# Two chunks to a block: the order of TensorE's work, and six load buffers, in a fused time-mix and mixture-of-experts kernel

### Which function is being tuned?

```python
for t in range(S):
    kt, vt, rt = (k[:, :, t], v[:, :, t], r[:, :, t])
    cur = np.einsum('bhd,bhe->bhde', u[None] * kt, vt)
    y[:, :, t] = np.einsum('bhd,bhde->bhe', rt, state + cur)
    state = w[None, :, :, None] * state + np.einsum('bhd,bhe->bhde', kt, vt)
...
for e in range(E):
    h = np.maximum(x @ w1[e], 0.0)
    out += p[:, e:e + 1] * (h @ w2[e])
...
h = x @ w_in
g = np.where(h > 0.0, h, alpha * (np.exp(np.minimum(h, 0.0)) - 1.0))
return (g @ w_out).astype(np.float32)
```

### What was edited?

TensorE now goes unit by unit. In one turn it does the two steps of the expert's layers in one block (both layers' products), and then the quarter-array work of the whole unit in one block: both updates of the next unit, both transposes, both outputs, then both scores of the next unit. The steps begin at unit 4 instead of the tenth chunk. The state's new term moves from the scores' banks to the output's bank, so that an update waits for the unit before to be taken out of that bank. VectorE and ScalarE follow the same order. The first six units get buffers of their own, partly in space that is used later, and their loads wait for nothing; from unit 6 on two sets take turns. The first head group's move waits for one unit instead of three. The diff, cut to its core:

```diff
-LAG = 2 * GP + 1
+LAG = GP
+KS = NU + GP + 1
...
-WHI_SLOT = [2, 4, 6, 7, 9, 10, 11, 12]
-WLO_UNIT = [2, 3, 4, 4, 5, 5, 6, 7]
-assert D <= HP and KT * (HP - D) == D and THIRDS * TW == S and LW + D2 <= 512 and 2 * TW <= 512
+EARLY = 6
+WHI_AT = [1, 2, 3, 3, 4, 5, 5, 6]
+WLO_UNIT = [2, 3, 4, 4, 5, 6, 6, 7]
...
+def home(v):
+
+    return v if v < EARLY else v % 2
+
+
+def loads(v):
+
+    return 1 if v < EARLY else (v - EARLY) // 2 + 2
+
+
+def before(v):
+
+    return None if v < EARLY else v - 2 if v >= EARLY + 2 else v - EARLY
...
-        rT = region(2 * TW, DP).rearrange("p (b n) -> p b n", b=2)
-        kT = region(2 * TW, DP).rearrange("p (b n) -> p b n", b=2)
-        nat = region(2 * 5 * CW).rearrange("p (b k n) -> p b k n", b=2, k=5)
-        vl = region(2 * VL).rearrange("p (b n) -> p b n", b=2)
+        rkT = [region(2 * TW, DP) for _ in range(2)]
+        rkT += [gated[0:DP, i, :] for i in range(2)] + [lead_rk[:, i, :] for i in range(2)]
+        kT = [a[:, 0:TW] for a in rkT]
+        rT = [a[:, TW:2 * TW] for a in rkT]
+        nat = [region(5 * CW) for _ in range(2)] + [acc[:, 5 * CW * i:5 * CW * (i + 1)] for i in range(EARLY - 2)]
+        nat = [a.rearrange("p (k n) -> p k n", k=5) for a in nat]
+        vl = [region(VL) for _ in range(2)] + [lead_vl[:, i, :] for i in range(2)]
+        vl += [pb0[:, VL * i:VL * (i + 1)] for i in range(2)]
         r0 = region(2 * TW, DP).rearrange("p (b n) -> p b n", b=2)
         pb = arena[:, 0:(E - 1) * TOK]
         ex, neg, elu = [arena[:, (E - 1) * TOK + 2 * TT * i:(E - 1) * TOK + 2 * TT * (i + 1)].rearrange(
             "p (b n) -> p b n", b=2) for i in range(3)]
...
-        def heads_of(qq):
-
-            return [slice(0, D), slice(HP, DP)] if qq == GP - 1 else [slice(0, DP)]
+        def heads_of(u):
+
+            split = 0 < u < GP or u % GP == GP - 1
+            return [slice(0, D), slice(HP, DP)] if split else [slice(0, DP)]
...
             def load_rk(v):
-                b = v % 2
-                if v >= 2:
-                    sp.wait_ge(kc_done, v - 1)
-                    sp.wait_ge(rs_done, v - 1)
-                    sp.wait_ge(r0_done, v - 1)
-                sp.dma_start(kT[:, b, :], k_t[v]).then_inc(rk_in[b], 16)
-                sp.dma_start(rT[:, b, :], r_t[v]).then_inc(rk_in[b], 16)
+                b, old = home(v), before(v)
+                if old is not None:
+                    sp.wait_ge(kc_done, old + 1)
...
             def move_tail(t):
 
                 part = HP - D
-                sp.wait_ge(xlo_done, GP * t + GP - 1)
+                sp.wait_ge(xlo_done, GP * t + (GP - 1 if t else 1))
                 for hd in range(2):
                     for g in range(KT):
...
+            load_nat(1)
             load_vl(0)
-            load_nat(1)
+            load_rk(2)
+            load_nat(2)
+            load_vl(1)
             sp.dma_start(dpn[:, :, :], dp).then_inc(dp_in, 16)
-            load_vl(1)
             load_weights(0)
-            load_rk(2)
-            after = {2: [1], 3: [2, 3], 4: [4], 5: [5, 6], 6: [7], 9: [8, 9], 10: [10, 11]}
-            for k in range(2, NU):
-                if k + 1 < NU:
-                    load_rk(k + 1)
-                load_nat(k)
-                load_vl(k)
+            load_rk(3)
+            load_nat(3)
+            load_vl(2)
+            load_weights(1)
+            load_rk(4)
+            load_nat(4)
+            load_vl(3)
+            load_weights(2)
+            load_weights(3)
+            load_rk(5)
+            load_nat(5)
+            load_vl(4)
+            load_vl(5)
+            load_rk(EARLY)
+            after = {6: [6], 7: [7], 9: [8, 9], 10: [10, 11]}
+            for k in range(4, NU):
+                if k >= EARLY:
+                    if k + 1 < NU:
+                        load_rk(k + 1)
+                    load_nat(k)
+                    load_vl(k)
                 if k % GP == 0:
                     move_tail(k // GP - 1)
                 for f in after.get(k, []):
...
                 if k == 4:
                     sp.wait_ge(gateT_done, 1)
                     sp.dma_start(p_scratch, gateT).then_inc(p_stored, 16)
-                if k == 6:
+                    load_weights(4)
+                    load_weights(5)
+                if k == 7:
                     sp.wait_ge(p_stored, 16)
+                    sp.wait_ge(o_mm, 2 * EARLY)
...
@@ -539,24 +584,31 @@
             queries(0)
             dots(0)
             keys(1)
-            for a in range(JS + LAG + 2):
-                u, c = divmod(a, 2)
-                if a < NA:
-                    mask(a)
-                    state(a)
-                if c == 0 and 1 <= u <= NU:
+            state(0)
+            state(1)
+            for u in range(KS):
+                if 1 <= u <= NU:
                     evacuate(u - 1)
-                if c == 0 and u + 1 < NU:
+                if 1 <= u < NU:
+                    state(2 * u)
+                    state(2 * u + 1)
+                if u < NU:
+                    mask(2 * u)
+                    mask(2 * u + 1)
+                if u + 1 < NU:
                     queries(u + 1)
-                    dots(u + 1)
-                if c == 1 and u + 2 < NU:
+                for i in range(2):
+                    j = 2 * (u - LAG) + i
+                    if 0 <= j < JS:
+                        low_step(j)
+                    if i == 0 and u + 1 < NU:
+                        dots(u + 1)
+                if u + 2 < NU:
                     keys(u + 2)
-                if a == 1:
+                if u == 1:
                     gates()
-                if 0 <= a - LAG < JS:
-                    low_step(a - LAG)
-                t, f = divmod(a - LAG - 2, U8)
-                if t >= 0 and f == U8 - 1:
+                t, r = divmod(u - LAG - 1, GP)
+                if t >= 0 and r == GP - 1:
                     sums(t)
             dve.wait_ge(w0_free, 2 * TG)
             dve.sem_inc(w_free, KT)
...
@@ -680,20 +732,22 @@
             act.wait_ge(tr_mm, 1)
             nc.scalar.copy(pn[:, :, :].rearrange("p g (h d) -> p (g h) d", d=D),
                            psH2[0][:, :].rearrange("p (g d) -> p g d", d=HP)[:, :, 0:D]).then_inc(pn_done, 1)
-            for a in range(JS + LAG):
-                u, c = divmod(a, 2)
-                if c == 0 and 1 <= u <= NU:
+            for u in range(KS):
+                if 1 <= u <= NU:
                     evacuate(u - 1)
-                if a in WHI_SLOT:
-                    high_part(0, WHI_SLOT.index(a))
-                if a == 3:
+                if u == 2:
                     act.wait_ge(gate_mm, 1)
                     nc.scalar.copy(gateT, psH2[1][0:E * (TOK // P), 0:P]).then_inc(gateT_done, 1)
-                if a >= LAG:
-                    t, f = divmod(a - LAG, U8)
-                    relu_step(a - LAG)
-                    if t == TG - 1:
-                        next_group(0, t, f)
+                for i in range(2):
+                    j = 2 * (u - LAG) + i
+                    if 0 <= j < JS:
+                        t, f = divmod(j, U8)
+                        relu_step(j)
+                        if t == TG - 1:
+                            next_group(0, t, f)
+                for f in range(U8):
+                    if WHI_AT[f] == u:
+                        high_part(0, f)
...
-            def update(a):
-                u, c, t, g, s = chunk(a)
-                if s == LAST:
-                    return
+            def update(u):
+
                 pe.wait_ge(ks_done, u + 1)
-                if a >= 2:
-                    pe.wait_ge(st_done, states_to(a - 2))
-                pe.matmul(psA[a % 2][0:DP, LW:LW + D2], ks[:, u % 2, c, 0:DP],
-                          nat[:, u % 2, V_NOW, c * D2:(c + 1) * D2], start=True, stop=True,
-                          skip_group_check=True).then_inc(u_mm, 1)
+                if u >= 1:
+                    pe.wait_ge(st_done, states_to(2 * u - 1))
+                if u >= 2:
+                    pe.wait_ge(xlo_done, u - 1)
+                for c in range(2):
+                    if chunk(2 * u + c)[4] < LAST:
+                        pe.matmul(psY[0:DP, TW + c * D2:TW + (c + 1) * D2], ks[:, u % 2, c, 0:DP],
+                                  nat[home(u)][:, V_NOW, c * D2:(c + 1) * D2], start=True, stop=True,
+                                  skip_group_check=True).then_inc(u_mm, 1)
...
             def scores(a):
                 u, c, t, g, s = chunk(a)
                 if c == 0:
                     pe.wait_ge(kc_done, u + 1)
                     pe.wait_ge(rs_done, u + 1)
-                if a >= 2:
-                    pe.wait_ge(st_done, states_to(a - 2))
...
                     pe.wait_ge(vq_done, u + 1)
                     if u:
                         pe.wait_ge(xlo_done, u)
+                        pe.wait_ge(st_done, states_to(2 * u + 1))
```

(111 more changed lines are left out.)

9 lines of the change are left out of this document (5 added, 4 removed).

### What does the profiler show before the change?

The page is one execution under the profiler, slowest core; times in us unless marked ns, Lnnn a source line. Parts: engine busy times, 40 slices in busy tenths (PEclk is TensorE's granted clock), DMA queues, the critical chain, the costliest instruction groups (busy, mean ns, idle before and its releaser), DMA issues.

```text
span 743.2 us, 14704 instructions
## 1 busy us (share of the span) xinstructions
PE 722.5 (97%) x5777; PEld 629.1 (85%) x5777; DVE 340.3 (46%) x801; ACT 173.8 (23%) x303; POOL 198.3 (27%) x248
## 2 busy tenths in 40 slices
PE   7778999999999999999999999999999999999997
PEld 4668999999999888888888888888889899898987
DVE  6545666776632222314132241323365545645454
ACT  2112111111113211123110331122332324422231
POOL 5677455644514300034000250000600002500000
PEclk9779999999999999999999999999999999999999
DMA  6655544343415300023000140000410001101011
GB/s 169 196 168 165 154 147 125 107 114 109 117 45 175 107 1 0 0 64 106 0 0 0 42 127 0 0 0 0 120 51 0 0 0 46 40 0 43 0 42 42
DMA packets 26446, 48.73 MB, mean 66 GB/s; under 512 B 3824, under 2 KB 13856, under 8 KB 26272
## 3 DMA queue, kind: packets, MB, share of 16 engines
q1 hardware_dynamic: 26400, 48.10, 22.0%
HBM read 44.53 MB, written 2.38 MB: 63 GB/s over the span
## 4 chain that ended last, share of the span: by engine, by line
PE 90%; DMA 3%; POOL 2%; SPq 2%; issue 1%; DVE 1%; ACT 0%; POOLq 0%; DVEq 0%
PE psW L739 9%; PE psW L741 9%; PE psW L740 9%; PE psH L739 8%; PE psH L740 8%; PE psH L741 8%; PE psA L740 5%; PE psA L741 5%; PE psA L739 5%; PE psA L765 4%; PE psY L790 3%; PE psY L741 3%; PE psY L740 3%; PE psY L739 3%; DMA arena<-in_rows 3%; PE psA L750 1%
## 5 line engine op out<-in xcount | busy, mean ns | idle before, releaser
L351 POOL TENSOR_TENSOR w_lo<-raw,w_hi 128x768 fp32r<-128x768 f32 x48 | 90.2, 1894 | 361.9 <-ACT w_hi L640 361.9
L739 PE MATMUL psH<-x,w_hi 128*128 (+1 forms) x324 | 114.8, 354 | 0.0
L741 PE MATMUL psH<-x,w_lo 128*128 (+1 forms) x324 | 111.8, 345 | 0.0
L740 PE MATMUL psH<-x,w_hi 128*128 (+1 forms) x324 | 111.6, 345 | 0.0
L739 PE MATMUL psW<-h_hi,w_hi 128*128 128x256 f32 (+1 forms) x288 | 97.4, 338 | 0.0
L741 PE MATMUL psW<-h_hi,w_lo 128*128 128x256 f32 (+1 forms) x288 | 97.2, 338 | 0.0
L740 PE MATMUL psW<-h_lo,w_hi 128*128 128x256 f32 (+1 forms) x288 | 97.2, 337 | 0.0
L570 DVE SCALAR_TENSOR_TENSOR h_lo<-psA,h_hi 128x512 fp32r<-128x512 f32 x36 | 24.9, 692 | 102.1 <-ACT h_hi L662 102.1
L741 PE MATMUL psA<-x,w_lo 128*128 x180 | 70.4, 391 | 0.0
L740 PE MATMUL psA<-x,w_hi 128*128 x180 | 70.3, 391 | 0.0
L739 PE MATMUL psA<-x,w_hi 128*128 x180 | 70.0, 389 | 0.0
(11 more groups left out here) (101 smaller groups left out, 1240.6 us busy)
## 6 DMA issues: line engine op xcount, KB each, us to landing
raw<-in_w_units SPq DMA_DIRECT2D x48, 384.0 KB, 3.3
arena<-in_rows SPq DMA_DIRECT2D x24, 288.0 KB, 3.1
arena<-in_v_l SPq DMA_DIRECT2D x24, 288.0 KB, 2.9
arena<-in_k_t SPq DMA_DIRECT2D x24, 112.0 KB, 2.2
arena<-in_r_t SPq DMA_DIRECT2D x24, 112.0 KB, 2.6
arena<-in_rows SPq DMA_DIRECT2D x24, 96.0 KB, 3.2
arena<-p_scratch SPq DMA_DIRECT2D x1, 2304.0 KB, 8.7
out<-acc SPq DMA_DIRECT2D x12, 192.0 KB, 1.9
```

The lines of the kernel that those rows point to most:

```text
L351: nc.gpsimd.tensor_tensor(w_lo[:, f, :], raw[:, f % RAW, :], w_hi[:, f, :].bitcast(F32), ALU.subtract).then_inc(w_done, 1)
L739: pe.matmul(o, a_hi, b_hi, start=start, stop=False, skip_group_check=True)
L740: pe.matmul(o, a_hi, b_lo, start=False, stop=False, skip_group_check=True)
L741: return pe.matmul(o, a_lo, b_hi, start=False, stop=stop, skip_group_check=True)
```

### How long did it take before?

| | before |
|---|---|
| median of 3 runs | 743.64 us (742.52 to 745.1) |
| the profiled execution | 745.88 us, its span 743.2 us |
| TensorE busy, share of the span | 722.5 us, 97% |
| VectorE / ScalarE / GpSimd busy | 340.3 / 173.8 / 198.3 us |
| chain that ended last | PE 90%, DMA 3%, POOL 2%, SPq 2% |
| mean DMA rate | 66 GB/s over the span, 168 GB/s in the first 30 us |
| granted TensorE clock, 20 to 60 us / 80 to 400 us | 0.74 / 1.00 |

### What was expected?

The prediction took loads to bind the kernel before about 70 us and TensorE from there to 222 us. From 743.6 us it took 11 us for the early part and 4 us for fewer switches, giving 729 us, range 720 to 738.

### Faster or slower?

New time over old: 0.9839, so faster.

The kernel after the change takes 732.41 us (median of 4 runs, 731.70 to 734.35), against 743.52 us before (median of 4 runs): a ratio of 0.9839, 95% interval 0.9806 to 0.9872. The profiled execution took 731.75 us, its span is 729.9 us; the span before was 743.2 us, so the two traces differ by 13.3 us, 2.2 us more than the medians, mostly because the profiled execution before took 745.88 us, 2.4 us above its median.

A forecast was written before the change was run, and what follows sets the result against it.

The forecast's parts named there:

- 11 us from the early part: Up to unit 6: removing GpSimd's wait for rows loaded into one of two buffer sets gains 11 us, new waits counted.
- GpSimd would run free and start unit 6 at 44 us: Units 1 to 6: about 4.5 us per unit and 1.81 us per split put unit 6 at 44 us, 14 us earlier.
- The discount for new waits: Early part: updates following the evacuation of the unit before, and half-clock stretches, cut the gain from 14 us to 11.
- 4 us from switching half as often: Steady part: TensorE changes between full-array and quarter-array work half as often, 0.2 us for each of 20 units, 4 us.
- all waits would be hidden behind the full-array block: Steady part: waits of evacuation, state and mask should be hidden behind the full-array block of 4.3 us.
- the work that TensorE has left behind this point is the same, so the gain reaches the end: After unit 6's start: TensorE's remaining work is unchanged, so the early 11 us lasts to the kernel's end.
- The rival, a slower end: Longer blocks expose evacuation, state, mask and products, 1 us in each of 20 units; splits eat the head start: 750 us; chance 0.04.
- The stretches at half clock that I expected: Early part: stretches at clock 0.50 with TensorE fully busy, like the one before, counted among what reduces 14 us to 11.

### Why was the prediction right?

**The direction and the main cause were right: the loads of the first units, which no longer wait for buffers.** The forecast was 729 us, in a range of 720 to 738; the measured time is 732.4 us, 11.1 us under 743.5 us. With the six load buffers alone and the old order of TensorE the kernel took 734.5 us, 10.0 us under the kernel before on the same chip. The chain of the kernel before shows why. In units 2 to 5 (a unit is 256 tokens of one pair of heads) it is the loop of one unit; here GpSimd's work on unit 2, the queue, and the rows of unit 3 (start, duration, what):

```profile
23.82 0.60 POOL arena L384
24.50 0.33 SPq L270
24.87 0.43 SPq L271
25.39 0.37 SPq L278
25.81 3.47 DMA arena<-in_rows
29.48 0.59 POOL rk L362
```

The queue issues its loads in order. The rows of unit 3 stand behind the keys of unit 4, which need a buffer that GpSimd only frees when it is done with unit 2's `r0`; then come 1.3 us of issuing and 3.5 us until the rows land. TensorE has no part in this loop. With the new order alone unit 5 started on GpSimd at 47.42 us, as before (47.47); with the buffers alone at 37.80 us.

**"11 us from the early part" was nearly right**: about 12.0 us by the traces of the kernels before and after. These two traces lie 13.3 us apart and the medians 11.1 us, mostly because the execution before that was profiled took 2.4 us more than its median; so the early part may be worth up to 2 us less. The step inside it, that GpSimd would run free and start unit 6 at 44 us, was too optimistic: unit 6 started at 47.40 us, because GpSimd now waits 3.8 us in four units for VectorE's sums, which stand behind the evacuation, the state and the mask of the unit before. The discount for new waits, from 14 us to 11, was about as large as needed; its size was a guess.

**"4 us from switching half as often" was right in size, by two errors that nearly cancel.** I had put a switch at 0.2 us per unit. With the order alone, where no wait disturbs TensorE between units 6 and 23, a unit takes 8.25 us instead of 8.65, a gain of 0.38 us for the same work; with one more entry into the quarters per unit, on the same products, it takes 8.53 us. So a switch costs 0.28 us there, some 40% more than my estimate from the first product after a chunk alone; the other 0.1 us of the gain is not explained. The cost lies in two places: the state's products followed by a product over the full array take 0.32 us, against 0.22 us when quarter work follows, and two transposes each followed by quarter work take 0.47 us, against 0.31 us for two together. The Trainium skill, "TensorEngine Tiling (Array Packing)", section "Key Properties", says that a change of the tiling mode drains TensorE. The 0.28 us for one more entry per unit fits that, though no row shows the drain itself. The order alone gained 6.5 us in this way from unit 6 to 23, and the change only 3.8 us. My step that all waits would be hidden behind the full-array block was wrong: updates between units 6 and 23 came late because GpSimd had their keys (`ks`) ready late, the longest after rows that had come late. Four of them show idle time, 0.17 to 0.52 us, 1.1 us in all. By the starts more is lost: six units take 2.6 us more than the same units with the order alone, because the profile counts TensorE as busy to the end of the product before, which reaches into the wait. TensorE's row of that longest update, then GpSimd's of the same unit, from the two timelines of the kernel after:

```profile
112.79 0.63 PE L806 MATMUL psY<-arena,ks 128*112 128x96 f32 x4 [0.52 <-POOL ks L418]
```

```profile
110.48 0.60 POOL L407 TENSOR_TENSOR rk<-arena 128x192 f32<-128x192 f32 x1 [5.53 <-DMA arena<-in_rows]
```

How often this happens differs from one execution to another: with only the sums at the end moved, one unit lost 0.8 us to it.

**The step that failed: "the work that TensorE has left behind this point is the same, so the gain reaches the end".** The work is the same, the waits are not. At the end of the recurrence the last turns have no quarter-array block any more. VectorE writes out the finished sums behind the second low part of a turn, and TensorE may not start the next group before that: 1.95 us of idle time, and 0.53 us more before the last group's first step. With the sums placed between the two low parts, and nothing else changed, TensorE's wait of 1.95 us went and the span fell from 729.9 to 727.7 us. This end is the largest difference that the traces show: against the forecast's 11 + 4 us they have 1 us more in the early part, 0.2 us less in the dense part and 2.5 us less at the end. The rest of what the forecast missed is the distance between traces and medians. Such a wait can also cost more than its length: in two other kernels with the same wait, the order alone and the one with one more entry into the quarters per unit, TensorE ran at a granted clock of 0.50 for some 3 us after it, and the stretch from unit 23 to the end took 1.5 and 1.8 us longer than in the kernel after.

**The rival, a slower end, did not come.** It wanted 1 us of exposed waiting in each of 20 units; the traces show 2.6 us in all between units 6 and 23. The stretches at half clock that I expected did come: 0.57 from 26 to 30 us, 0.70 from 42 to 46. Counted as busy time times what is missing from the full clock, in windows of 4 us from 14 to 70 us, TensorE lost 10 us to the clock before and 2.7 us after. That looks like most of the gain, but up to unit 5 it is none: with unused products that kept the clock at 1.00 up to 46 us, and 1.6 us lost in all, the kernel took 746.3 us against 745.1, and units 2 to 4 went no faster (17.4 us from the start of unit 2 to that of unit 4, against 16.8). TensorE was waiting for the loads there, and a faster wait is worth nothing. Between unit 5 and unit 6 it is different. There the chain of the kernel before goes through TensorE, 4.8 us of products from 50.45 to 55.23 us, most of it at half clock (0.50 from 50 to 54 us), then through ScalarE to a weight split that GpSimd makes before unit 6. What a full clock would give there was not measured: the unused products stood in TensorE's own way after unit 5.

**What I did not foresee: the parts overlap.** The order alone brought 8.4 us and the loads alone 10.0, but both together only 11.1. By the spans of the profiled executions the buffers bring 3.6 us on top of the order (733.5 to 729.9 us), and the order 1.7 us on top of the buffers (731.6 to 729.9). The prediction had one gain for the loads and one for the switches, and none for what the order does early; it came near the time because that gain is not had twice, which is luck. Up to unit 5 the order alone gains nothing. After it, it is 7.3 us ahead at unit 6 by the traces, with the expert's steps put into idle time; and one number of the change, the weight split moved from unit 5 to unit 6, is worth 2.8 us in the kernel before by itself (742.3 us against 745.1), as it takes a wait of 2.70 us for ScalarE out of GpSimd's way. Together with the buffers the order adds next to nothing up to unit 6, 12.0 us against 11.9 us with the buffers alone. One reason is in the traces: with both, GpSimd waits for VectorE's sums and starts unit 5 at 41.11 us, with the buffers alone at 37.80 us. That the loads also remove the idle time which the order would fill is likely but was not isolated. How much of the rest of the order's early gain comes from the steps starting earlier and how much from a higher clock between 50 and 66 us stays open.

### What carries over to other kernels?

Follow the chain in the first units until it closes into a loop, and see which engines are in it: here, up to unit 5, GpSimd, the queue and a landing, and TensorE's slowness was a result. When two parts of a change fill the same idle time, their gains are not to be added; ask for each what it would do alone. When the order of a steady loop is changed, look at its last turns separately, because there the work is missing that hid the waits.

### What did the runs show of the hardware that I had not expected?

A round of entering and leaving quarter-array work costs about 0.3 us in a unit of 8.25 us, on the same products (8.53 us with one round more). A stretch in which TensorE is fully busy can still be at half clock after it had waited: in the kernel before it was busy 4.00 of 4 us from 50 to 54 us at a granted clock of 0.50, after it had been busy 2.92 of 4 us before.

VectorE's small operation on `gate`, 48 elements per partition, took 0.24 us before and 1.50 us in the kernel after, where it ran from 22.98 to 24.48 us beside GpSimd's split from 22.61 to 24.41 us. It took 1.50 us again in the two other kernels in which it started 0.4 us after that split, and each time ended within 0.1 us of its end. In the order alone, where it started 0.4 us ahead of the split, it took 0.53 us. That the split holds it back fits all of these, but was not tested by itself.
